# Norm squares folded by VectorE, three of the second batch's score groups in the prologue, first token sums on GpSimd

### What is the reference?

```python
B, N, C = (2, 6016, 256)
def _attn_ref(q, k, v, tau):
    qn = q / (np.linalg.norm(q, axis=1, keepdims=True) + 1e-06)
    kn = k / (np.linalg.norm(k, axis=1, keepdims=True) + 1e-06)
    s = kn.transpose(0, 2, 1) @ qn / tau
    s = s - s.max(-1, keepdims=True)
    a = np.exp(s)
    a /= a.sum(-1, keepdims=True) + 1e-09
    return v @ a
def _moe_ref(x, w_in, w_out):            # 256 -> 2048 -> 256
    h = x @ w_in
    return (h - np.tanh(h)) @ w_out
def _moe2_ref(x, w_gate, w_val, w_out):  # 256 -> 1536 -> 256
    gate = 1.0 / (1.0 + np.exp(-(x @ w_gate)))
    return (gate * (x @ w_val)) @ w_out
# x = attention output as (12032, 256); result = _moe2_ref(_moe_ref(x))
```

### What does the change do?

It does this:

- The first batch is taken in 17 groups, of 1, 3 (fifteen times) and 1 tiles, and the third group's load waits until the first has landed.
- VectorE adds the three columns of squares and the last group's squares into one (`fold0`), and `norms0` has 4 matmuls in place of 24.
- Groups 0, 1 and 2 of the second batch have their scores worked in the prologue, around `spread_q_scale(0)`. ScalarE keeps that sum in `s_sb` (`keep_early`), and the later copy becomes an addition. Their squares are worked in the first pair. Group 2 has a buffer over the first batch's squares, so its load waits for the norms, and the queue's later loads wait with it.
- The first two token sums go from VectorE to GpSimd. Piece 3 moves behind `m6` and `m2` of the first quad.
- On ScalarE the weight roundings `wo_hi` and the token rounding `x_hi(0, 6)` come later, and the tables for the root and the exponential are called up by small activations at other places.

```diff
-    GROUPS = 16
+    GROUPS = 17
     G1 = 2
     GROUPS1 = 24
+    EARLY1 = 3
...
+        qk1_more = at("qk1_more", [P, 2, G1, C], F32, ATT + 18432)
...
-        GROUP_QUADS = [(i, n) for i in (1, 2, 3, 4) for n in (1, 2, 3, 4, 5, 6)]
-        assert len(GROUP_QUADS) == GROUPS1
+        GROUP_QUADS = [(0, 5), (0, 6), (0, 7)] + [(i, n) for i in (1, 2, 3, 4) for n in (1, 2, 3, 4, 5, 6)][0:21]
+        assert len(GROUP_QUADS) == GROUPS1 and GROUP_QUADS[EARLY1][0] == 1
...
+        def slot1(g):
+
+            return g if g < EARLY1 else (g - EARLY1) % 2
+
+        def loads1(g):
+            return 32 * sum(slot1(x) == slot1(g) for x in range(g + 1))
+
+        def before1(g):
+
+            return max(x for x in range(g) if slot1(x) == slot1(g))
+
+        def tile1(g):
+            return qk1_more if slot1(g) == 2 else qk1_raw[:, slot1(g)]
...
         def group_tiles(g):
-            return (0, 2) if g == 0 else (2 + G * (g - 1), G)
+            if g == 0:
+                return 0, 1
+            return (1 + G * (g - 1), G) if g < GROUPS - 1 else (T - 1, 1)
...
-                    sp.wait_ge(s1_done, g - 1)
+                if g >= EARLY1:
+                    sp.wait_ge(qk1_sq_done, before1(g) + 1)
+                    sp.wait_ge(s1_done, before1(g) + 1)
+                if g == 2:
+                    sp.wait_ge(norm_ready, 1)
                 for x in range(2):
-                    sp.dma_start(qk1_raw[:, g % 2, x, 0:group_count(g), :],
-                                 qk_v[1][x][:, G1 * g:G1 * g + group_count(g), :]).then_inc(qk1_loaded[g % 2], 16)
+                    sp.dma_start(tile1(g)[:, x, 0:group_count(g), :],
+                                 qk_v[1][x][:, G1 * g:G1 * g + group_count(g), :]).then_inc(qk1_loaded[slot1(g)], 16)
 
             for g in range(QK_SLOTS):
+                if g == 2:
+                    sp.wait_ge(qk_loaded[0], 32)
                 load_qk0(*group_tiles(g), g)
             sp.dma_start(tau_sb[:, :], tau.to_broadcast([P, 1])).then_inc(tau_loaded, 16)
...
             load_raw(0)
+            load_qk1(0)
+            load_qk1(1)
             for n in range(3):
                 load_win0(n)
+            load_qk1(2)
             load_wo(0, "A", 0)
             load_wo(0, "A", 1)
             for n in range(3, FH // 2):
                 load_win0(n)
-            load_qk1(0)
-            load_qk1(1)
...
+            def first_sums():
+
+                w = width(0)
+                pool.wait_ge(raw_loaded, 32)
+                pool.tensor_tensor(stmp[:, 0, 0:w], raw[:, 1, 0, 0:w], raw[:, 1, 1, 0:w], ALU.add).then_inc(sums_made, 1)
+                pool.wait_ge(sums_made, 1)
+                pool.tensor_tensor(stmp[:, 1, 0:w], stmp[:, 0, 0:w], raw[:, 0, 0, 0:w], ALU.subtract).then_inc(sums_made, 1)
+
+            first_sums()
             wo_lo(0, "A", 0)
             combine7(0, "A", 1)
+            lo7(0, "A", 1)
             wo_lo(0, "A", 1)
-            lo7(0, "A", 1)
...
-                pe.wait_ge(acc_done, GROUPS - 1)
...
+                pe.wait_ge(acc_done, GROUPS - 1 + G)
+                order = [(x, m) for x in range(2) for m in range(CK)]
+                for n, (x, m) in enumerate(order):
+                    ins = nc.tensor.matmul(O[:, 0, x * CK + m:x * CK + m + 1], sq_acc0[:, x, 0, m * P:(m + 1) * P],
+                                           one[:, :], start=n == 0, stop=n == len(order) - 1, skip_group_check=True)
                 ins.then_inc(norm_ready, 1)
...
+                if b == 0 and n == 3:
+                    pe.wait_ge(early_kept, 1)
...
-                if g == 0:
+                pe.wait_ge(qk1_loaded[slot1(g)], loads1(g))
+                if g == EARLY1:
                     pe.wait_ge(piece_evac, 16)
                 count = group_count(g)
                 for m in range(CK):
...
             for g in range(GROUPS):
                 group0(g)
+            group1(0)
             spread_q_scale(0)
+            group1(1)
+            group1(2)
             transposes(0)
...
             m1(quads[0])
             m5(quads[0])
-            piece(0, 3)
             for Q in quads:
                 before = quads[Q.s - 1] if Q.s > 0 else None
                 after = quads[Q.s + 1] if Q.s + 1 < TOTAL else None
                 m6(Q)
                 m2(Q)
+                if before is None:
+                    piece(0, 3)
...
-                if g is not None:
+                if g is not None and g >= EARLY1:
                     group1(g)
...
+            def keep_early():
+                act.wait_ge(s1_done, EARLY1)
+                A.activation(s_sb[:, :, :], ring[:, 3].rearrange("p (m c) -> p m c", m=CK), ACT.Copy).then_inc(early_kept, 1)
...
             for g in range(GROUPS):
                 group0(g)
+            act.wait_ge(one_set, 1)
+            A.activation(warm[:, 0:1], one[:, :], ACT.Sqrt)
             roots(0)
+            A.activation(warm[:, 1:2], one[:, :], ACT.Exp)
             x_hi(0, 0)
             x_hi(0, 1)
-            act.wait_ge(one_set, 1)
-            A.activation(warm[:, :], one[:, :], ACT.Exp)
             x_hi(0, 2)
-            wo_hi(0, "A", 0)
             x_hi(0, 3)
-            wo_hi(0, "A", 1)
             exps(0)
             copy_at(0)
+            keep_early()
             x_hi(0, 4)
             x_hi(0, 5)
-            x_hi(0, 6)
             evac_piece(0, 0)
             first_hi(0)
             first_hi(1)
+            x_hi(0, 6)
             evac_piece(0, 1)
+            wo_hi(0, "A", 0)
             seed(quads[0])
             hi7(0, "A", 1)
             keep_m5(quads[0])
             evac_piece(0, 2)
+            wo_hi(0, "A", 1)
...
+            def fold0():
+
+                last = [qk_sq[:, (GROUPS - 1) % 2, :, t, :] for t in range(group_tiles(GROUPS - 1)[1])]
+                adds = [sq_acc0[:, :, t, :] for t in range(1, G)] + last
+                for n, sq in enumerate(adds):
+                    if n == G - 1:
+                        dve.wait_ge(sq_done, GROUPS)
+                    dve.wait_ge(acc_done, GROUPS - 1 + n)
+                    V.tensor_tensor(sq_acc0[:, :, 0, :], sq_acc0[:, :, 0, :], sq, ALU.add).then_inc(acc_done, 1)
...
-                V.tensor_copy(s_sb[:, :, :], ring[:, 3].rearrange("p (m c) -> p m c", m=CK)).then_inc(s_copied, 1)
+                dve.wait_ge(early_kept, 1)
+                V.tensor_tensor(s_sb[:, :, :], s_sb[:, :, :], ring[:, 3].rearrange("p (m c) -> p m c", m=CK), ALU.add)\
+                 .then_inc(s_copied, 1)
...
             for g in range(GROUPS - 1):
                 group0(g)
+            fold0()
             dve.wait_ge(tau_loaded, 16)
             link(V.reciprocal(tau_sb[:, :], tau_sb[:, :]))
-            sum1(0)
-            sum2(0)
             norm_inverses(0, 0)
             norm_inverses(0, 1)
             dve.wait_ge(s_done, GROUPS)
@@ -1349,11 +1402,12 @@
             sum4(0)
             sum3(0)
             inverse_sums(0)
-            for c in range(4, 7):
+            for c in range(4, 6):
                 x_lo(0, c)
             first_unit()
             for part in range(2):
                 first_lo(part)
+            x_lo(0, 6)
```

More of the change, by code:

```diff
@@ L38, in attention_moe_kernel @@
     G = 3
-    GROUPS = 16
+    GROUPS = 17
     G1 = 2
     GROUPS1 = 24
+    EARLY1 = 3
     QUADS = {"A": FH // 2, "B": FP}
     assert CK == 2 and N <= 512 and len(WIDTHS) == PAIRS and 2 * sum(WIDTHS) == SEQ
-    assert T == G * (GROUPS - 1) + 2 == G1 * (GROUPS1 - 1) + 1
+    assert T == G * (GROUPS - 2) + 2 == G1 * (GROUPS1 - 1) + 1
     assert FH == 16 and FP == 12 and BATCHES == 2
@@ L119, in attention_moe_kernel @@
         stat = at("stat", [P, 3, CK], F32, SMALL + 64)
-        warm = at("warm", [P, 1], F32, SMALL + 96)
+        warm = at("warm", [P, 2], F32, SMALL + 96)
         tau_sb = at("tau_sb", [P, 1], F32, SMALL + 128)
@@ L152, in attention_moe_kernel @@
         qk_loaded = [sem(f"qk_loaded{s}") for s in range(QK_SLOTS)]
-        qk1_loaded = [sem(f"qk1_loaded{s}") for s in range(2)]
+        qk1_loaded = [sem(f"qk1_loaded{s}") for s in range(3)]
         win0_loaded = [sem(f"win0_loaded{n}") for n in range(8)]
@@ L189, in attention_moe_kernel @@
         s1_done = sem("s1_done")
+        early_kept = sem("early_kept")
         sums_made = sem("sums_made")
@@ L409, in load_qk1 @@
             def load_qk1(g):
-                if g >= 2:
-                    sp.wait_ge(qk1_sq_done, g - 1)
-                    sp.wait_ge(s1_done, g - 1)
+                if g >= EARLY1:
[3 more added lines that the diff above has]
+                    sp.wait_ge(norm_ready, 1)
                 for x in range(2):
-                    sp.dma_start(qk1_raw[:, g % 2, x, 0:group_count(g), :],
-                                 qk_v[1][x][:, G1 * g:G1 * g + group_count(g), :]).then_inc(qk1_loaded[g % 2], 16)
+                    sp.dma_start(tile1(g)[:, x, 0:group_count(g), :],
```

(23 more changed lines are left out.)

### Where does the old version spend its time?

How to read it: one execution, slowest core, us unless ns; L and a number is a source line. 1 busy time by engine, 2 the same in 40 slices (tenths; PEclk the granted TensorE clock), 3 DMA queues, 4 the chain that set the end, 5 groups by cost and what they waited for, 6 DMA issues and landing times.

```text
span 2166.8 us, 27828 instructions
## 1 busy us (share of the span) xinstructions
PE 2150.8 (99%) x9653; PEld 1808.9 (83%) x9653; DVE 1412.8 (65%) x2143; ACT 1300.8 (60%) x2202; POOL 319.5 (15%) x475
## 2 busy tenths in 40 slices
PE   9999999999999999999999999999999999999999
PEld 7788888888988888888898888888898888888888
DVE  5676666666766666666556777777786665566654
ACT  5676666666665565555557666666676555455554
POOL 0432121211670000000044000000067000000000
PEclk9999999999999999999999999999999999999999
DMA  9102212112120010100111101101112001010000
GB/s 312 43 11 68 69 40 69 39 66 71 42 66 15 26 39 0 40 17 21 64 40 52 39 1 39 39 1 37 43 56 66 20 20 39 1 40 27 11 20 18
DMA packets 57821, 93.55 MB, mean 43 GB/s; under 512 B 4433, under 2 KB 32337, under 8 KB 57681
## 3 DMA queue, kind: packets, MB, share of 16 engines
q1 hardware_dynamic: 57680, 91.77, 12.6%
HBM read 67.11 MB, written 24.64 MB: 42 GB/s over the span
## 4 chain that ended last, share of the span: by engine, by line
PE 98%; DMA 1%; DVE 0%; ACT 0%; issue 0%; SPq 0%; DVEq 0%
PE ring L347 51%; PE acc L347 41%; PE acc L543 2%; PE ring L543 2%; PE ring L610 1%; DMA qk_raw<-k 0%; PE acc L610 0%; DMA raw<-x_kept 0%; PE acc L567 0%; DVE work L1214 0%; ACT out_sb L984 0%; PE ring L576 0%; SPq L358 0%; ACT work L922 0%; ACT s_sb L798 0%
## 5 line engine op out<-in xcount | busy, mean ns | idle before, releaser
L347 PE MATMUL ring<-xp,w 128*128 128x512 f32 (+1 forms) x5040 | 1271.3, 387 | 2.3 <-DVE work L1214 2.2
L347 PEld LDWEIGHTS ring<-xp,w 128*128 128x128 f32 x5040 | 945.5, 188 | 182.2 <-DVE work L1214 4.5
L347 PE MATMUL acc<-gp,wo 128*128 128x512 f32 (+1 forms) x4032 | 1032.6, 386 | 1.2 <-DVE gp L1260 0.5
L347 PEld LDWEIGHTS acc<-gp,wo 128*128 128x128 f32 x4032 | 755.9, 188 | 146.2 <-DVE gp L1260 2.8
L1214 DVE TENSOR_TENSOR work<-ring,work 128x512 f32<-128x512 f32 (+1 forms) x240 | 163.3, 680 | 250.7 <-PE ring L347 249.0
L962 ACT ACTIVATE gp<-work 128x512 fp32r<-128x512 f32 (+1 forms) x144 | 89.7, 623 | 321.2 <-DVE work L1240 321.2
L1206 DVE TENSOR_TENSOR ring<-ring,work 128x512 f32<-128x512 f32 (+1 forms) x240 | 165.1, 688 | 163.0 <-PE ring L347 162.3
L1260 DVE TENSOR_TENSOR gp<-work,gp 128x512 fp32r<-128x512 f32 (+1 forms) x240 | 168.4, 702 | 101.2 <-ACT gp L962 91.9
L1265 DVE TENSOR_TENSOR gp<-work,gp 128x512 fp32r<-128x512 f32 (+1 forms) x240 | 164.9, 687 | 102.7 <-ACT gp L970 102.7
L893 ACT ACTIVATE work<-ring 128x512 f32<-128x512 f32 (+1 forms) x240 | 141.1, 588 | 106.8 <-PE ring L347 106.7
L887 ACT ACTIVATE ring<-ring 128x512 f32<-128x512 f32 (+1 forms) x240 | 137.5, 573 | 17.4 <-PE ring L347 1.1
(11 more groups left out here) (104 smaller groups left out, 1591.1 us busy)
## 6 DMA issues: line engine op xcount, KB each, us to landing
raw<-v_t SPq DMA_DIRECT2D x20, 512.0 KB, 5.1
x_kept<-out_sb SPq DMA_DIRECT2D x20, 512.0 KB, 3.0
raw<-x_kept SPq DMA_DIRECT2D x20, 512.0 KB, 4.9
out_t<-out_sb SPq DMA_DIRECT2D x20, 512.0 KB, 3.0
wo_raw<-w_out SPq DMA_DIRECT2D x28, 256.0 KB, 3.0
qk_raw<-q SPq DMA_DIRECT2D x24, 256.0 KB, 2.7
qk_raw<-k SPq DMA_DIRECT2D x24, 256.0 KB, 3.0
qk_raw<-q SPq DMA_DIRECT2D x15, 384.0 KB, 3.5
```

Of the source, the lines that this page charges most:

```text
L347: ins = nc.tensor.matmul(out, w[c][a], x[c][d], start=first and n == 0, stop=last and n == len(terms) - 1, skip_group_check=True)
```

### How fast was the old version?

| | |
|---|---|
| profiled execution's own time | 2168.94 us |
| its span | 2166.8 us |
| TensorE matmul busy | 2150.8 us (99%), 9653 instructions |
| VectorE busy | 1412.8 us (65%) |
| ScalarE busy | 1300.8 us (60%) |
| GpSimd busy | 319.5 us (15%) |
| chain that ended last | PE 98%, DMA 1%, the rest about 1% |
| in that chain, first batch's scores (`acc L543`) | 2% |
| in that chain, second batch's scores (`ring L543`) | 2% |

### What was expected?

The prediction took TensorE to bound the kernel at 98% of the chain of waits. It summed 5.2 us in the stream and 3.2 us net in the prologue to 8.4 us gained, forecasting 2160.5 us, range 2157.0 to 2164.5.

### Did it help?

Run time stayed within half a per cent, down by 0.48%.

The kernel after takes 2160.05 us, the median of 4 runs from 2159.44 to 2160.52, against 2169.78 us before in the runs beside it. The ratio is 0.9952, with a 95% interval from 0.9937 to 0.9967. By the medians the gain is 9.7 us. The kernel before scatters from 2168.27 to 2173.4 us, and its profiled execution is a fast one: the profiled executions are 8.4 us apart (2168.94 and 2160.52 us), their spans 8.1 us (2166.8 and 2158.7 us).

What follows compares the result with a forecast made beforehand.

Steps and rivals of the forecast that it cites:

- The moved score groups: Second batch's stream: three of 24 score groups, 1.74 us each, leave a stretch without gaps, 5.2 us gained; they fill TensorE's idle time.
- a filling of idle time: Prologue: the moved groups fill TensorE's idle time in the norm and exponential chain; no separate gain given.
- The fold: Prologue: 48 norm matmuls took 5.26 us; 8 remain, about 0.9 us, with VectorE's three adds done before TensorE gets there.
- the slow score matmuls behind them: Prologue, behind the norm matmuls at clock 0.50: 6 score matmuls took 2.78 us; 2 at full clock take 0.4.
- The earlier start: Start of the prologue: a first load of one tile, no longer shared with four groups, should save about 1 us.
- The copied attention matrix at 55.0 us: Prologue: norm sums end near 47.5 us, then about 7.2 plus some 0.5 us; matrix copied 5.2 us earlier.
- The orders of ScalarE and GpSimd: Prologue behind the copied matrix: weight roundings and low parts delay kept product and first tanh by about 2 us.
- The way to a slower kernel: First quad starved by over 9 us by moved loads and new orders, ending near 2172 us; chance of slower 0.02.
- the 3.2 us forecast: Prologue: net gain of 3.2 us, the matrix copied 5.2 us earlier less 2 us taken back for the new orders.

### Why was the prediction right?

The prediction was 2160.5 us and 8.4 us gained; the measured time is 2160.05 us, 9.7 us below the kernel before by the medians, and the profiled executions are 8.4 us apart. The main cause of the gain is TensorE's program: three score groups at 1.73 us each left a stream that had no gap (5.2 us), and 40 norm matmul records left the prologue (3.8 us up to the end of the first quad, with that alone in the kernel before). Point by point:

- **The moved score groups: right.** With them put back alone the kernel took 2167.05 us, 7.0 us more. 5.2 us of that are the groups in the stream (8 matmul records of 217 ns, three times). The rest was not in the prediction, which saw the groups only as a filling of idle time: without them TensorE is nearly idle from 49.7 to 52 us, its clock is 0.50 for 6.7 us, and the matmuls of the first pieces take 6.46 us, not 5.45.
- **The fold: right, and the other gains hang on it.** The norm matmuls had been put at 4.4 us less, and the slow score matmuls behind them, which held up the chain, at 0.8 us less. The kernel before with the fold alone took 2164.55 us, 5.0 us less; its matrix was copied 3.7 us earlier and its first quad done 3.8 us earlier. The other way round, the kernel after with the old 24 norm matmuls (and the old start) took 2168.59 us, no faster than the kernel before: the clock fell in the middle of the norm matmuls, to 0.50 for 10 us, and the first moved group, now in the path, ran at half speed. So the two gains don't add up as the sum has them: fold alone 5.0 us, all the rest alone about nothing (0.9996, interval 0.9987 to 1.0005), both 9.7 us. Without the fold the copied matrix came 3.9 us later than in the kernel before, so the groups lost most of their 5.2 us in the prologue, and the new orders took the rest. The groups without the fold and with the old orders were not tried.
- **The earlier start, put at 1 us: wrong.** Scores began 0.84 us earlier (3.37 us, not 4.21), yet the norm sums ended at 48.6 us, where 47.5 had been forecast. With the old start put back alone they ended 0.7 us earlier still, and the first quad was done at the same time as in the kernel after (2161.09 us in time, which the noise does not set apart). TensorE's first matmuls go at half speed or less (520 ns each in the first group, not 217), and the term took no account of it: behind the single small tile and 0.64 us of idle time the second group's 12 matmuls, 2.6 us at full speed, took 5.1 us (4.4 to 5.6 us in other profiles with this start). With 5 matmuls of ones ahead of the first group and 3 behind it they took 2.86 us; with the 5 alone 4.7 us. What exactly brings full speed earlier stays open.
- **The copied attention matrix at 55.0 us: 1.0 us too early,** for this reason. From the norms' end to the copy 7.2 us and a wait of 0.5 us had been forecast; it took 7.4 us, since the transposes began 0.15 us behind the exponentials and hardly waited for the third moved group.
- **The orders of ScalarE and GpSimd, put at 2 us: right in size and in the jobs named.** From the copied matrix to the end of the second narrow product of the first quad it took 18.0 us before and 19.9 us after. With the fold alone in the kernel before, and so the old orders, it was 17.9 us; with two jobs of GpSimd swapped in the kernel after, 17.8 us. The 2 us are the second unit's rounding, for which ScalarE stood idle for 2.95 us: the chain of waits runs from ScalarE's late rounding of output weights (62.10 to 62.63 us) through GpSimd's 1.42 us of low parts, which need it, and the unit's sums behind them to 66.05 us. Either link can be taken out: the swap on GpSimd removes the 2 us with both roundings where they are, and the roundings put early on ScalarE remove them (last part 17.3 us) with GpSimd as it is.
- **The way to a slower kernel** (moved loads and new orders starve the first quad by over 9 us) did not come: no matmul of the first quad waited for a load (the 3.0 us that TensorE waited there were all for VectorE and ScalarE).

The total came nearer than its terms, and that is luck. Up to the end of the first quad's narrow products 2.25 us were gained and not the 3.2 us forecast, chiefly for the start that gained nothing. Two things that no term had made up for it: 0.6 us in the stream, mostly small waits that differ between executions, and 0.3 us outside the spans. That the medians are 9.7 us apart and not 8.4 is in good part the kernel before, whose median beside the kernel after was 0.85 us above the 2168.93 us from which the forecast started.

### What carries over to other kernels?

Price narrow matmuls and gaps by what the clock does in and behind them, not by their own time: here 24 norm matmuls in place of 4 (with the old start) cost 8.5 us, not 4.4, once other work stood behind them in the path. Work moved from a full stream into a gap paid twice here, 5.2 us in the stream and about 1.2 us by the clock that it kept up; with the old norm matmuls ahead of it, the same work ran at half clock and brought nothing. Before an engine is given a job that "fits somewhere", look at what queues behind it in program order: swapping two jobs of GpSimd, 1.4 us of work, shortened the way from the copied matrix to the full stream by 2.1 us in the profile (0.8 us in time, within the noise), and a new order on ScalarE took 3.3 us off the kernel.

### What did the runs show of the hardware?

- TensorE's clock fell while the engine was busy without a gap, on matmuls with one column: 1.00 from 45.8 to 48.2 us, 0.50 from 48.3 to 58.4 us, in the kernel after with the old norms. In the kernel before it read 1.00 over all 5.3 us of the same matmuls and 0.50 right behind them, so the point differed between the two profiles.
- At the start of the program the profile's clock column reads 1.00 although score matmuls take 400 ns and more, not 217; the durations tell the speed there. Matmuls of ones ahead of the first group and behind it brought full speed earlier, in three of three profiles: 2.86 us for 12 matmuls against 4.39 us without them. The Trainium skill, "TensorE: Matmul & The Clock Gate", section "What's actually happening", says that "the default state is throttled, and activity releases the throttle"; these rows agree in so far as the first matmuls were the slow ones.
- VectorE operations of 128x4 elements took 0.55 and 0.90 us, not 0.17, while GpSimd worked a 128x512 addition, and ended with it; one with an input in PSUM took 0.16 us in the same time. The Trainium skill, "GPSIMD Engine Reference", section "Specifications", names shared interfaces to SBUF, with contention for VectorE instructions with two SBUF inputs or in a two-port mode; the trace agrees for the addition with two SBUF inputs (0.90 us), and shows the wait to last to the end of GpSimd's instruction. The other slowed operation (0.55 us) has one SBUF input, and no trace shows its mode. The same first operation on the norms took 0.27 us in one profile of the kernel after and 0.66 us in the other, each time up to the end of the second token sum; in the kernel before, in the fold alone, and with the old norm matmuls, where no token sum ran beside it on GpSimd, it took 0.16 or 0.17 us. So moving the token sums to GpSimd put 0.1 to 0.5 us into the norm chain of the kernel after. What it saved elsewhere was not tried with them back on VectorE.
